# Retention's last tiles: state and values as one product of 128 rows

## The diff under test

For a tail, one buffer per batch now holds, for each head, 64 rows of the tail's values and 64 rows of the state; another holds 64 rows of masked scores and 64 rows of decayed queries. One product over 128 rows then gives both parts of the output, and the separate product with the state is left out for tails. VectorE decays the tail's queries into that second buffer after the mask of tile 3; the scores of the tail read them there. ScalarE writes the last state of a batch into the rows of the values' buffer that the layout leaves empty. GpSimd no longer decays the tails' queries. The values of each batch's tail are loaded (256 KB for each of 4 batches) and decayed by themselves.

```diff
@@ -168,7 +168,7 @@
         qk_tails = []
         for j in range(2):
             qk_tails.append(at(f"qk_tail{j}", c, [2, PAIRS, TAIL])); c += 2 * PAIRS * TAIL
-        v_tails_s = [at(f"v_tail{j}", c + j * DM, [DM]) for j in range(2)]; c += 2 * DM
+        v_tails_s = [at(f"v_tail{j}", c + j * DM, [DM]) for j in range(BATCH)]; c += BATCH * DM
         qdec = at("qdec", c, [PAIRS * SEQ]); c += PAIRS * SEQ
         tables = at("tables", c, [TABLES]); c += -(-TABLES // 8) * 8
         mask = tables[:, 0:P]
@@ -207,12 +207,12 @@
         qk_in = [sem(f"qk_in{j}") for j in range(TILE_SLOTS)]
         kv_in = [sem(f"kv_in{j}") for j in range(TILE_SLOTS)]
         qk_tail_in = [sem(f"qk_tail_in{j}") for j in range(2)]
-        tail_in = [sem(f"tail_in{j}") for j in range(2)]
+        tail_in = [sem(f"tail_in{j}") for j in range(BATCH)]
         first_in, first_dec = sem("first_in"), sem("first_dec")
         raw_in = [sem(f"raw_in{j}") for j in range(2)]
         win_in = [sem(f"win_in{k}") for k in range(KM)]
         wout_in = [sem(f"wout_in{i}") for i in range(K1 // 2)]
-        zeroed, q_ready, v_ready = sem("zeroed"), sem("q_ready"), sem("v_ready")
+        zeroed, q_ready, v_ready, tails_ready = sem("zeroed"), sem("q_ready"), sem("v_ready"), sem("tails_ready")
         scores_done, update_done, out_done = sem("scores_done"), sem("update_done"), sem("out_done")
         masked, state_ready, x_ready = sem("masked"), sem("state_ready"), sem("x_ready")
         win_hi, win_lo, wout_hi, wout_lo = sem("win_hi"), sem("win_lo"), sem("wout_hi"), sem("wout_lo")
@@ -270,16 +270,15 @@
 
         def q_made(b, t):
 
-            return step(b, t) + 2
+            return b * FULL + t + 2
 
         def v_made(b, t):
 
-            return step(b, t) + 1 - (b + t // FULL) // 2
-
-        def rows_at(b, t):
-
-            r0 = b % 2 * TAIL if t == FULL else 0
-            return slice(r0, r0 + SEQ_TILES[t][1])
+            return step(b, t) + 1
+
+        def rows_at(t, h):
+
+            return slice((1 - h) * TAIL, (2 - h) * TAIL) if t == FULL else slice(0, P)
 
         def place(b, t):
 
@@ -304,11 +303,16 @@
             return kv_in[j], 16 * (turn_of + 1)
 
         def values(b, t, cols):
-            return v_tails_s[b // 2][:, cols] if t == FULL else kv_of(b, t)[:, 1, cols]
+            return v_tails_s[b][:, cols] if t == FULL else kv_of(b, t)[:, 1, cols]
 
         def masked_scores(b, t, h):
 
             return ret_tail[:, b % 2, h] if t == FULL else ret[:, step(b, t) % 2, h]
+
+        def queries(b, t, p, h):
+
+            at_rows = slice(h * HDIM, (h + 1) * HDIM)
+            return ret_tail[at_rows, b % 2, h, p, :] if t == FULL else qk_of(b, t)[at_rows, 0, p, :]
 
         def scores_at(i, h):
 
@@ -372,8 +376,7 @@
                     if (b, t) != (0, 0):
                         load_tile(b, t)
                 load_qk(b, FULL)
-                if b == 0:
-                    load_tail_values(0)
+                load_tail_values(b)
             for b in range(2, BATCH):
                 for t in range(FULL):
 
@@ -386,7 +389,7 @@
                 load_qk(b, FULL)
                 if b == 2:
                     load_win(KM - 1)
-                    load_tail_values(1)
+                load_tail_values(b)
             for dst, src in ((idn, ident), (gln, g_ln)):
                 sp.dma_start(dst[:], src).then_inc(consts_in, 16)
             for i in range(K1 // 2):
@@ -482,7 +485,8 @@
 
             for b in range(BATCH):
                 for t in range(NT):
-                    decayed(b, t)
+                    if t < FULL:
+                        decayed(b, t)
                     if (b, t) in WIN_LO_AT:
                         lo_win(WIN_LO_AT.index((b, t)))
 
@@ -570,6 +574,15 @@
                 if u >= STATES:
 
                     act.wait_ge(out_done, step(*divmod(u - STATES, UPDATES)) + 2)
+                if t == UPDATES - 1:
+
+                    act.wait_ge(v_ready, v_made(b, FULL))
+                    for h in range(2):
+                        at_rows = slice(h * HDIM, (h + 1) * HDIM)
+                        own = lambda a: a[at_rows].rearrange("p (c s d) -> p c s d", s=2, d=HDIM)[:, :, h, :]
+                        last = act.activation(own(v_tails_s[b]), own(ps_update), ACT.Copy)
+                    last.then_inc(state_ready, 1)
+                    return
                 act.activation(state[:, u % STATES, :], ps_update, ACT.Copy).then_inc(state_ready, 1)
 
             def keep_x(b, t):
@@ -590,7 +603,7 @@
                 act.wait_ge(wout_in[k // 2], 16)
                 act.activation(wout[:, 0, k, :], wout_raw[:, k, :], ACT.Copy, scale=gln[:, k:k + 1]).then_inc(wout_hi, 1)
 
-            act.wait_ge(zeroed, 5)
+            act.wait_ge(zeroed, 3)
             act.activation(st(0, VAR), minus_half[:], ACT.Copy)
             for b in range(BATCH):
                 for t in range(NT):
@@ -756,8 +769,6 @@
         def _(dve):
             dve.memset(zeros[:], 0.0).then_inc(zeroed, 1)
             dve.memset(ps_update, 0.0).then_inc(zeroed, 1)
-            dve.memset(ret_tail[TAIL:P, 0], 0.0).then_inc(zeroed, 1)
-            dve.memset(ret_tail[0:TAIL, 1], 0.0).then_inc(zeroed, 1)
             dve.memset(minus_half[:], -0.5).then_inc(zeroed, 1)
 
             def decay_of(t):
@@ -770,23 +781,31 @@
             def decayed_values(b, t):
                 if t < FULL:
                     dve.wait_ge(*kv_landed(b, t))
-                elif b % 2 == 0:
-                    dve.wait_ge(tail_in[b // 2], 16)
                 else:
-                    return
+                    dve.wait_ge(tail_in[b], 16)
                 v = values(b, t, slice(0, DM)).rearrange("p (h c) -> p h c", h=HEADS)
                 dec = vdec[:, t, :].unsqueeze(2).to_broadcast([P, HEADS, HDIM])
                 dve.tensor_tensor(v, v, dec, ALU.mult).then_inc(v_ready, 1)
 
+            def tail_queries(b):
+                t0, nq = SEQ_TILES[FULL]
+                dve.wait_ge(qdec_made, FULL)
+                dve.wait_ge(*qk_landed(b, FULL))
+                for h in range(2):
+                    at_rows = slice(h * HDIM, (h + 1) * HDIM)
+                    dec = qdec[at_rows, PAIRS * t0:PAIRS * (t0 + nq)].rearrange("p (c q) -> p c q", c=PAIRS)
+                    dve.tensor_tensor(ret_tail[at_rows, b % 2, h], qk_of(b, FULL)[at_rows, 0], dec,
+                                      ALU.mult).then_inc(tails_ready, 1)
+
             def mask_scores(b, t):
                 _, nq = SEQ_TILES[t]
                 i = step(b, t)
-                at_rows = rows_at(b, t)
-                causal_of = mask[at_rows, at_rows].unsqueeze(1).to_broadcast([nq, PAIRS, nq])
                 if i >= 2:
 
                     dve.wait_ge(out_done, i - 1)
                 for h in range(2):
+                    at_rows = rows_at(t, h)
+                    causal_of = mask[at_rows, at_rows].unsqueeze(1).to_broadcast([nq, PAIRS, nq])
                     dve.wait_ge(scores_done, 2 * i + h + 1)
                     dve.tensor_tensor(masked_scores(b, t, h)[at_rows],
                                       scores_at(i, h)[at_rows, 0:PAIRS * nq].rearrange("k (c q) -> k c q", c=PAIRS),
@@ -815,6 +834,8 @@
                     mask_scores(b, t)
                     if step(b, t) + 1 < STEPS:
                         decayed_values(*divmod(step(b, t) + 1, NT))
+                    if t + 1 == FULL:
+                        tail_queries(b)
                     if b == 0 and t + 2 < NT:
                         decay_of(t + 2)
             lo_x(1)
@@ -965,7 +986,7 @@
             pe.wait_ge(zeroed, 1)
             for _ in range(WARM):
                 pe.matmul(ps_out0[1][:, 0, 0:BANK], zeros[:, 0:P], zeros[:], start=True, stop=True)
-            pe.wait_ge(zeroed, 5)
+            pe.wait_ge(zeroed, 3)
 
             def rows_of(h):
                 return slice(h * HDIM, (h + 1) * HDIM)
@@ -983,6 +1004,9 @@
                 if i == 0:
                     pe.wait_ge(q_ready, 1)
                     pe.wait_ge(first_in, 16)
+                elif t == FULL:
+                    pe.wait_ge(tails_ready, 2 * (b + 1))
+                    pe.wait_ge(*qk_landed(b, t))
                 else:
                     pe.wait_ge(q_ready, q_made(b, t))
                     pe.wait_ge(*qk_landed(b, t))
@@ -994,8 +1018,8 @@
                         pe.wait_ge(q_ready, 2)
                         pe.wait_ge(qk_in[0], 16)
                     for h in range(2):
-                        last = pe.matmul(scores_at(i, h)[rows_at(b, t), p * nq:(p + 1) * nq], qk_of(b, t)[rows_of(h), 1, p, :],
-                                         qk_of(b, t)[rows_of(h), 0, p, :], start=True, stop=True, skip_group_check=True)
+                        last = pe.matmul(scores_at(i, h)[rows_at(t, h), p * nq:(p + 1) * nq], qk_of(b, t)[rows_of(h), 1, p, :],
+                                         queries(b, t, p, h), start=True, stop=True, skip_group_check=True)
```

(9 more changed lines are left out.)

## What the kernel has to compute

```python
def _attn_ref(q, k, v):
    scores = np.matmul(q, k.transpose(0, 1, 3, 2)) / np.sqrt(64)
    gamma = 1.0 - 2.0 ** (-5.0 - np.arange(8))
    rel = np.arange(576)[:, None] - np.arange(576)[None, :]
    Dmat = np.where(rel >= 0, gamma[:, None, None] ** rel, 0.0)
    return np.matmul(scores * Dmat, v)

x = attn_out.transpose(0, 2, 1, 3).reshape(2304, 512)
x = _moe_ref(x, ...)      # 512 -> 1024 -> 512, SoLU and layer norm
return _moe2_ref(x, ...)  # 512 -> 2048 -> 512, gate (h + 1)^2 / 4 between -1 and 1
```

## The kernel as it stood

| What | Value |
|---|---|
| Profiled execution, its own time | 658.14 us |
| Its span in the trace | 656.3 us |
| TensorE (PE) busy | 648.2 us, 99% |
| VectorE (DVE) busy | 435.1 us, 66% |
| ScalarE (ACT) busy | 267.7 us, 41% |
| GpSimd (POOL) busy | 302.9 us, 46% |
| Chain that ended last | PE 89%, POOL 4%, DMA 3% |

### Profiler output for the unedited kernel

How to read it: one execution, slowest core, us unless ns; L and a number is a source line. 1 busy time by engine, 2 the same in 40 slices (tenths; PEclk the granted TensorE clock), 3 DMA queues, 4 the chain that set the end, 5 groups by cost and what they waited for, 6 DMA issues and landing times.

```text
span 656.3 us, 10682 instructions
## 1 busy us (share of the span) xinstructions
PE 648.2 (99%) x4092; PEld 568.5 (87%) x4092; DVE 435.1 (66%) x682; ACT 267.7 (41%) x502; POOL 302.9 (46%) x229
## 2 busy tenths in 40 slices
PE   8999999999999999999999999999999999999998
PEld 5888888888878888999999999999999999999996
DVE  6679785184184277047777777777777777777777
ACT  2353575265265256134334343343333333333331
POOL 3567167547368137315644544356445433322232
PEclk9999999999999999999999999999999999999999
DMA  9996404772874607054444444744445548544412
GB/s 339 406 407 258 129 0 177 255 276 99 314 259 163 254 1 289 0 177 163 190 177 177 177 176 177 272 177 177 181 181 201 200 178 308 217 198 196 178 65 96
DMA packets 31009, 129.03 MB, mean 197 GB/s; under 512 B 2800, under 2 KB 12272, under 8 KB 22768
## 3 DMA queue, kind: packets, MB, share of 16 engines
q1 hardware_dynamic: 30528, 128.01, 50.7%
q10 hardware_dynamic: 432, 0.36, 0.2%
HBM read 100.57 MB, written 27.79 MB: 196 GB/s over the span
## 4 chain that ended last, share of the span: by engine, by line
PE 89%; POOL 4%; DMA 3%; DVE 1%; ACT 1%; issue 1%; SPq 0%; ACTq 0%; POOLq 0%
PE psum L1170 30%; PE psum L1146 26%; PE psum L1059 13%; PE psum L1090 12%; PE psum L1033 2%; PE psum L997 2%; PE psum L1072 2%; DMA o_by_pair<-outs 1%; POOL win L480 1%; POOL pieces L510 1%; PE psum L1027 1%; DMA qk<-qk 1%; DMA outs_raw<-w_out 1%; POOL qk L476 1%; PE psum L1011 1%
## 5 line engine op out<-in xcount | busy, mean ns | idle before, releaser
L551 POOL TENSOR_TENSOR gs<-gate,gs 128x384 fp32r<-128x384 f32 x96 | 117.5, 1224 | 223.0 <-ACT gs L727 223.0
L1170 PE MATMUL psum<-o_ring,gs 128*128 128x512 f32 (+1 forms) x870 | 200.7, 389 | 0.0
L1170 PEld LDWEIGHTS psum<-o_ring,gs 128*128 128x128 f32 x870 | 162.2, 188 | 32.9 <-DVE acc L942 0.3
L1146 PE MATMUL psum<-toks,w_ring 128*128 128x384 f32 x1008 | 179.5, 335 | 0.2 <-ACT kept L704 0.2
L1146 PEld LDWEIGHTS psum<-toks,w_ring 128*128 128x128 f32 x1008 | 175.9, 188 | 2.4 <-ACT kept L704 0.5
L1059 PE MATMUL psum<-win,xs 128*128 128x512 f32 x432 | 103.2, 394 | 1.1 <-DVE xs L803 1.1
L727 ACT ACTIVATE gs<-gate 128x384 fp32r<-128x384 f32 x96 | 50.4, 525 | 127.9 <-DVE gate L924 127.9
L912 DVE TENSOR_TENSOR sums<-psum,kept 128x384 f32<-128x384 f32 x72 | 40.0, 557 | 84.8 <-PE psum L1146 84.7
L1059 PEld LDWEIGHTS psum<-win,xs 128*128 128x128 f32 x432 | 79.8, 188 | 17.4 <-DVE xs L803 1.4
L924 DVE SCALAR_TENSOR_TENSOR gate<-sums,gate 128x384 f32<-128x384 f32 x72 | 88.2, 1225 | 2.5
L1090 PE MATMUL psum<-lnT,wout 128*128 128x512 f32 x384 | 88.3, 390 | 0.0
(11 more groups left out here) (80 smaller groups left out, 605.6 us busy)
## 6 DMA issues: line engine op xcount, KB each, us to landing
w_ring<-w_by_pair SPq DMA_DIRECT2D x24, 1792.0 KB, 8.8
o_ring<-o_by_pair SPq DMA_DIRECT2D x24, 1024.0 KB, 4.8
w_by_pair<-pieces SPq DMA_DIRECT2D x8, 1792.0 KB, 7.3
kv<-kv SPq DMA_DIRECT2D x16, 512.0 KB, 8.9
o_by_pair<-outs SPq DMA_DIRECT2D x8, 1024.0 KB, 9.7
qk<-qk SPq DMA_DIRECT2D x15, 512.0 KB, 8.3
out<-acc SPq DMA_DIRECT2D x17, 256.0 KB, 6.8
outs_raw<-w_out SPq DMA_DIRECT2D x8, 512.0 KB, 5.5
```

The source lines that it names most:

```text
L551: pool.tensor_tensor(gs[i % 2][q][:, 1, :], gate[:, n % 2], gs[i % 2][q][:, 0, :].bitcast(F32), ALU.subtract).then_inc(gate_lo, 1)
L1146: last = pe.matmul(bank, w_ring[j][:, w, a, k, :], toks[g % 2][:, t, b, k, :], start=(first and k == 0 and (w, t) == (0, 0)), stop=(last_o ...
L1170: last = pe.matmul(ps_o[(m + part) % 4][:, to], gs[j][q][:, x, cols], o_ring[j][:, w, c, to], start=(c == 0 and (x, w) == (0, 0)), stop=(c ...
```

## Timing with the edit

Run time went up by 1.3%.

The changed kernel takes 668.01 us (median of 5 runs, 666.77 to 669.16) against 658.75 us before (median of 5 runs, 657.74 to 660.84): the ratio is 1.0129, with a 95% interval of 1.0112 to 1.0146, so it is slower by about 9.3 us.

What follows compares the result with a forecast made beforehand. TensorE was taken to set the pace, except a GpSimd stretch in batch 2. Stalls of 3 x 0.7 + 2.5 us less 1.56 us saved gave about +3.0 us: 661.6 us forecast, range 659.4 to 664.0 us.

Steps and rivals of the forecast that it cites:

- The direction and the place: Slower by over 0.2% (chance 0.77): the tails' scores on TensorE wait for queries VectorE makes after the mask of tile 3.
- the size of the stalls: TensorE's stalls before the tails' scores, one per batch: 3 x 0.7 + 2.5 us, 4.6 us in all.
- 1.56 us of products left out: Eight products with the state leave each tail, 0.39 us of TensorE per batch, 1.56 us in all.
- 0.7 us each in batches 0, 1 and 3: Batch 1: queries ready near 34.2 us, scores began at 33.52 us, about 0.7 us stall; same taken for 0 and 3.
- 2.5 us in batch 2: Mask ends at 48.91 us, queries come near 50.9 us against a scores' start at 48.46 us: 2.5 us stall.
- undisturbed length: In batch 1, VectorE's value decay priced at 0.68 us undisturbed and the queries at 0.77 us, from two 64 x 256 operations.
- the length that the kernel before happened to show: In batch 2, VectorE's value decay priced at the 1.25 us it took beside GpSimd before the change.
- relief for GpSimd: Dropping the tail's query decay takes 1.14 us of GpSimd work off the chain in batch 2.
- The chance that all of it comes back: Other side: queries done before TensorE needs them, 1.56 and 1.14 us return, about 656.0 us; faster by over 0.2%: 0.10.

## Afterwards

### Why the prediction was wrong

**The direction and the place were right.** Slower was forecast because the tails' scores would wait for queries that VectorE makes after another mask and a decay. That is the main cause: with VectorE's query products left out (the tails' outputs then lack the part from the state), and GpSimd making the scores' copy, the kernel took 659.0 us in place of 668.0 us, the time before within the measurement (ratio 0.9998, 0.9982 to 1.0013). With the scores' wait taken away by GpSimd's copy, VectorE's products kept, it took 663.1 us; most of the rest came through the mask that stands behind the same products, for which TensorE waited 3.4 us in that trace.

**The step that failed is the size of the stalls: 4.6 us forecast, 10.2 us measured.** In the sum (stalls of TensorE before the tails' scores, less 1.56 us of products left out) the terms were 0.7 us each in batches 0, 1 and 3 and 2.5 us in batch 2. Batch 3 was right (0.74 us), as GpSimd is idle there. Batches 0 and 1 took 1.69 and 1.70 us and batch 2 took 6.06 us, because the sum priced the operations at their undisturbed length (0.68 and 0.77 us), or at the length that the kernel before happened to show (1.25 us), while GpSimd ran beside them. In batch 2 the value decay took 2.86 us and the queries 2.89 us. (The 0.77 us, besides, was that of masks, which read PSUM; beside GpSimd masks keep their length, and the queries do not.) That GpSimd does this was shown: with GpSimd held until the queries were made, they took 0.67 and 0.86 us, the stall was 1.85 us, and the kernel 662.7 us.

The Trainium skill states the rule (SBUF — State Buffer, section Who interferes with whom): VectorE and GpSimd share a port pair, an instruction of VectorE with two SBUF inputs contends with GpSimd's reads, and whichever comes first holds the pair for its whole instruction. This case's traces agree: the decay with two SBUF inputs ended 0.55 us after the 2.33 us weight split beside it, and the masks, with one input in PSUM, kept 1.27 us a pair.

**The length from the old trace did not carry over, because the change moved its neighbour.** These rows of batch 2 are from the trace before the change:

```profile
44.80 2.35 POOL L480 TENSOR_TENSOR win<-win_raw,win 128x1024 fp32r<-128x1024 f32 x1
44.83 2.88 DVE L779 TENSOR_TENSOR kv<-kv,tables 128x512 f32<-128x512 f32 x1
...
47.12 1.17 POOL L476 TENSOR_TENSOR qk_tail<-qk_tail,qdec 128x256 f32<-128x256 f32 x1
...
48.26 1.27 POOL L476 TENSOR_TENSOR qk<-qk,qdec 128x512 f32<-128x512 f32 x1
48.83 1.25 DVE L779 TENSOR_TENSOR v_tail<-v_tail,tables 128x512 f32<-128x512 f32 x1
49.50 2.80 POOL L480 TENSOR_TENSOR win<-win_raw,win 128x1024 fp32r<-128x1024 f32 x1
```

The 1.25 us was measured beside a GpSimd query product of 1.27 us, and the next weight split began 0.67 us behind the decay. The change took the tail's query decay, 1.17 us, off GpSimd. VectorE came to the decay 0.64 us later than before, at 49.47 us, but GpSimd to its split no later, at 49.45 us: now the split of 2.33 us was ahead of the decay. So the work that the prediction counted as relief for GpSimd put a longer operation in VectorE's way. This order is read from the two traces. With the scores' own copy the 1.17 us were back on GpSimd and the value decay of batch 2 took 0.68 us, but that run took the scores' wait away too; none tried the order alone. The price could have been read before: the second row is a value decay of the same shape beside a weight split, and it took 2.88 us.

**The clock was not in the sum.** In the long stall the granted clock fell from 1.00 to 0.50 and stayed there until about 61 us. The work from the tail's scores to the next update of the state took 6.44 us; with the stall filled by six products whose results are overwritten, the clock stayed at 1.00 and the same work took 3.68 us. So 2.8 us more, by one pair of traces; the time of that run, 668.7 us, did not show it; its trace lost as much at other places. The Trainium skill (TensorE: Matmul & The Clock Gate, section What's actually happening) has the clock at one of two levels, set by how busy the array has been; here the fall in the stall, and its absence when the stall was filled, agree.

**The saving was there, and the stalls outweighed it.** 1.56 us of TensorE's work had been counted. In the two traces of the changed layout whose clock stayed at 1.00 throughout (the scores' own copy, and GpSimd made to wait) TensorE was busy for 646.6 and 645.4 us, against 648.2 us before: 1.6 and 2.8 us less. The chance that all of it comes back, with 1.14 us of GpSimd's, was rightly held low: the queries were never there in time.

**What stays open.** Behind the retention layer the changed kernel loses another 2.2 us in its trace, a loss that the prediction did not have: VectorE's operands for the second layer came 2.1 us late (1.1 and 0.9 us in two traces of the kernel before), and loads of the weight ring 0.8 us late (never before). All five kernels with the change show some of this, the one without VectorE's queries too. Both waits follow transfers through memory. One of them, a write of converted weights that stands on the chain to the late operands, took 7.79 us in both traces of the kernel before and 8.40 to 9.62 us in the five with the change; whether the larger input or its place in memory lengthens it was not tried. The terms do not add up either: 10.2 + 2.8 + 2.2 - 1.56 = 13.6 us, while the trace is 10.6 us longer. Waits that TensorE had in the layer before the change (2.5 us, 1.2 us of others after) make up 1.3 us of the difference; the other 1.7 us are not accounted for.

### What to carry to other kernels

Before moving work from GpSimd to VectorE, put the two engines' rows for that stretch side by side: here an operation of VectorE with two SBUF inputs took its own time plus most of what was left of GpSimd's operation (2.86 us for 0.68 us beside a split of 2.33 us), and the removed operation let GpSimd's next, longer one start in its place. A product that TensorE's next instruction needs belongs on an engine that is early (the scores' copy on GpSimd gave 4.9 us back), or ahead of VectorE's other work, which was not tried here; 1.56 us of matmuls saved do not pay for stalls of 1.7, 1.7 and 6.1 us. A stall as long as the last is to be priced with the slower clock behind it.

### What the runs showed of the hardware

Two operations of VectorE in a row are not let through together: GpSimd held up each of them. In batch 2 the two query products, 0.86 us together when GpSimd was idle, took 2.89 us beside two query products of GpSimd in a row (3.11 us together), and 3.97 us where a query product and then the weight split of 2.52 us ran beside them. The length of a VectorE row includes the time it was held up: the value decay's 2.86 us became 0.67 us when GpSimd was made to wait. So an engine shown busy for all of a stretch (VectorE for 6.00 of 6.00 us from 44 to 50 us, with 7 operations) may have been waiting for a good part of it.
